# Two more expert halves kept in a soft-MoE kernel's load ring, and fewer idle turns in its second layer

### What does this kernel compute?

```python
# 1. attention inside hash buckets: 2 batches, 8 heads, 768 tokens, 64 wide
mask   = bucket(q) [:, None] == bucket(k) [None, :]
scores = where(mask, scale * q @ k.T, -1e9)
x      = (exp(scores - max) / (sum + 1e-9)) @ v          # -> (1536, 512)
# 2. soft mixture of experts: 8 experts x 4 slots
logits = x @ phi                                          # (1536, 32)
slot_input = softmax_over_tokens(logits).T @ x            # (32, 512)
for e in range(8):                                        # w1 (512,1024), w2 (1024,512)
    slot_out[e] = relu(slot_input[e] @ w1[e]) @ w2[e]
x = softmax_over_slots(logits) @ slot_out
# 3. feed-forward layer, 2048 wide
h = x @ w_in
out = (h - tanh(h)) @ w_out
```

### What was edited?

1. `dynamic_dma_scratch_size` of the build is set to 512 bytes of a partition, and `base` falls from 16512 to 640.
2. The 15,872 bytes, together with the 512 of `sit` (which moves over the dead `dd`), hold `ring_n`, two more places. `OWN` becomes 13, so halves 0 to 12 are loaded during the attention. `region_a` and everything behind it keep their addresses, since 16512 + 512 = 640 + 16384. The ring has 20 places and 3 in `ring_x`.
3. Halves 23 to 31, not 21 to 31, take a second turn. The wait of the last one for `l2_done` 1 goes, since place 16 isn't used twice.
4. Halves 24 to 27 now lie where `win` goes, and each quarter waits for its own half: `l2_done` 9, 10, 11, 12. `wo_high(4..7)` waits for `l2_done` 8 (before: 6), `foldr` for 5 (before: 3).
5. Idle turns: `keep_warm(6)` ahead of halves 30 and 31, in place of `keep_warm(8)` ahead of 27 to 31.

```diff
-OWN = 11
+RUN = 11
+OWN = RUN + 2
 RING = OWN + 7
+DMA_ROOM = 512
...
-    base = 16512
+    base = DMA_ROOM + 128
...
-    sit = sb("sit", [P, KT, SLOTS])
+    ring_n = sb("ring_n", [P, OWN - RUN, KT, 512])
...
-    ring = sb("ring", [P, OWN, KT, 512])
+    ring = sb("ring", [P, RUN, KT, 512])
...
+    sit = nc.alloc_sbuf_tensor_at("sit", [P, KT, SLOTS], F32, offset=region_lg)
...
-    slot = ([ring[:, n] for n in range(OWN)] + [ring_b0[:, 0]] + [ring_b1[:, n] for n in range(RING - OWN - 1)]
-            + [ring_x[:, n] for n in range(3)])
-    second_turn = [3, 6, 7, 8, 9, 11, 12, 13, 14, 15, 16]
+    slot = ([ring[:, n] for n in range(RUN)] + [ring_n[:, n] for n in range(OWN - RUN)] + [ring_b0[:, 0]]
+            + [ring_b1[:, n] for n in range(RING - OWN - 1)] + [ring_x[:, n] for n in range(3)])
+    second_turn = [3, 6, 7, 8, 9, 11, 12, 13, 14]
...
-                elif n == XS + 13:
-                    sp.wait_ge(l2_done, 1)
...
             def load_win(n):
+                sp.wait_ge(l2_done, 9 + n)
...
-            sp.wait_ge(l2_done, 10)
             for n in range(4):
                 load_win(n)
...
-            act.wait_ge(l2_done, 6)
+            act.wait_ge(l2_done, 8)
...
-            dve.wait_ge(l2_done, 3)
+            dve.wait_ge(l2_done, 5)
...
-                    if m >= 27:
-                        keep_warm(8)
+                    if m >= 30:
+                        keep_warm(6)
...
-    nc = bacc.Bacc("TRN2", target_bir_lowering=False, num_devices=1)
+    nc = bacc.Bacc("TRN2", target_bir_lowering=False, num_devices=1, dynamic_dma_scratch_size=DMA_ROOM)
```

### What does the profiler show before the change?

The page is one execution under the profiler, slowest core; times in us unless marked ns, Lnnn a source line. Parts: engine busy times, 40 slices in busy tenths (PEclk is TensorE's granted clock), DMA queues, the critical chain, the costliest instruction groups (busy, mean ns, idle before and its releaser), DMA issues.

```text
span 464.4 us, 9844 instructions
## 1 busy us (share of the span) xinstructions
PE 452.2 (97%) x3551; PEld 362.9 (78%) x3551; DVE 341.2 (73%) x778; ACT 352.5 (76%) x676; POOL 161.1 (35%) x230
## 2 busy tenths in 40 slices
PE   8999999999999999999999999889999999999996
PEld 7788888898887988988998433465788888888885
DVE  3777777677677678677674468068999899979991
ACT  6787888878878778788774254068999999999961
POOL 4242452524506335155000010015455445535430
PEclk9999999999999999999999999998999999999999
DMA  8228237184281651722907999950000200020002
GB/s 306 81 47 320 79 87 301 45 279 130 66 323 37 217 190 45 240 61 83 404 4 289 379 428 418 422 239 1 1 1 0 91 2 1 1 90 0 3 0 92
DMA packets 17473, 67.38 MB, mean 145 GB/s; under 512 B 2705, under 2 KB 4625, under 8 KB 12305
## 3 DMA queue, kind: packets, MB, share of 16 engines
q1 hardware_dynamic: 17200, 66.60, 39.6%
q10 hardware_dynamic: 224, 0.16, 0.1%
HBM read 58.09 MB, written 3.15 MB: 132 GB/s over the span
## 4 chain that ended last, share of the span: by engine, by line
PE 91%; DMA 4%; DVE 2%; ACT 1%; issue 1%; POOL 0%; DVEq 0%; ACTq 0%; POOLq 0%
PE b L979 15%; PE b L964 13%; PE b L1162 10%; PE b L1164 9%; PE b L1163 9%; PE b L951 9%; PE b L952 7%; DMA ring_b<-in_w 4%; PE b L1085 3%; PE b L934 3%; PE b L1149 2%; PE b L997 2%; PE b L1021 1%; PE b L1001 1%; PE b L1041 1%; PE b L1188 1%
## 5 line engine op out<-in xcount | busy, mean ns | idle before, releaser
L715 DVE TENSOR_REDUCE st<-b 128x1 f32<-128x768 f32 x96 | 91.4, 952 | 58.0 <-PE b L952 57.9
L443 POOL TENSOR_TENSOR uu<-uu,sq 128x256 f32<-128x256 f32 x94 | 69.7, 763 | 110.0 <-ACT uu L579 110.0
L486 ACT ACTIVATE probs<-b,st 128x768 f32<-128x768 f32 x96 | 94.9, 988 | 11.2 <-DVE st L718 7.9
L497 ACT ACTIVATE pt<-b 128x512 f32<-128x512 f32 x96 | 56.8, 592 | 36.4 <-PE b L964 36.4
L964 PE MATMUL b<-const,probs 128*128 128x128 f32 x576 | 78.8, 273 | 0.0
L1162 PE MATMUL b<-woh,gh 128*128 128x512 f32 x192 | 75.9, 396 | 0.0
L1163 PE MATMUL b<-wol,gh 128*128 128x512 f32 x192 | 75.2, 392 | 0.0
L951 PE MATMUL b<-qk 96*128 96x384 f32 x192 | 74.1, 386 | 0.8 <-ACT probs L486 0.5
L964 PEld LDWEIGHTS b<-const,probs 128*128 128x128 f32 x576 | 66.6, 141 | 5.5 <-DVE pt L727 0.3
L404 POOL TENSOR_TENSOR qk<-raw,qk 64x256 fp32r<-64x256 f32 x48 | 33.8, 727 | 99.4 <-ACT qk L456 99.4
L952 PE MATMUL b<-qk 128*128 128x384 f32 x192 | 65.3, 340 | 0.0
(11 more groups left out here) (130 smaller groups left out, 788.7 us busy)
## 6 DMA issues: line engine op xcount, KB each, us to landing
ring<-in_w SPq DMA_DIRECT2D x16, 1024.0 KB, 9.3
ring_b<-in_w SPq DMA_DIRECT2D x13, 1024.0 KB, 11.1
raw<-in_k SPq DMA_DIRECT2D x16, 384.0 KB, 4.2
raw<-in_q SPq DMA_DIRECT2D x16, 384.0 KB, 4.8
wo_raw<-in_w_out SPq DMA_DIRECT2D x4, 1024.0 KB, 8.0
win<-in_w_in SPq DMA_DIRECT2D x4, 1024.0 KB, 17.0
ring_x<-in_w SPq DMA_DIRECT2D x3, 1024.0 KB, 9.8
out_tiles<-ost SPq DMA_DIRECT2D x12, 256.0 KB, 2.8
```

Source lines behind the costliest of these rows:

```text
L443: ins = pool.tensor_tensor(uu[:, r, cols], uu[:, r, cols], sq[:, r, cols], ALU.mult)
L486: act.activation(probs[:, h].rearrange("p (a n) -> p a n", a=2), score[h][:, :].rearrange("p (a n) -> p a n", a=2)[:, :, 0:HALF], ACT.Exp, ...
L497: act.activation(pt[:, n % 2, h, 0:PT_A], turned(u)[:, 0:PT_A], ACT.Copy).then_inc(pt_a, 1)
L715: dve.tensor_reduce(neg, score[h][:, :].rearrange("p (a n) -> p a n", a=2)[:, :, 0:HALF], AX.XY, ALU.max, negate=True).then_inc(max_done, 1)
```

### What were the times without the change?

| | us |
|---|---|
| median of 3 runs | 465.26 (465.11 to 465.29) |
| the profiled execution, its own time | 466.24 |
| its span, first to last instruction | 464.4 |
| layer 1, first product to last | 262.7 to 277.8 |
| layer 2, first product to last | 280.7 to 302.0 |
| first product of the feed-forward stage | 304.2 |

### What was expected?

The prediction took the number of halves streamed from the slot inputs to half 31 as the bound, then a chain of small steps and TensorE. Other terms were 0: 465.26 - 4.98 = 460.28 us, range 458.3 to 462.6.

### Faster or slower?

New time over old: 0.9897, so faster.

| | before | changed |
|---|---|---|
| median, us | 465.19 (464.33 to 465.29, 4 runs) | 459.86 (459.78 to 461.37, 4 runs) |
| ratio | | 0.9897, 95% interval 0.9874 to 0.9921 |
| profiled execution, its own time | 466.24 | 459.83 |
| its span | 464.4 | 457.9 |
| first group of layer 2 | 280.66 | 280.66 |

The changed kernel is 5.3 us faster by the medians and 4.8 by the ratio. The forecast was 460.28 us, 4.98 less than the median then known, and a range of 458.3 to 462.6.

A forecast was written before the change was run, and what follows sets the result against it.

The forecast's parts named there:

- Two halves fewer in the stream: Layer 2: 12 halves instead of 14 between slot inputs and half 31, 2.49 us each, gain 4.98 us.
- The stream stays full: Slot inputs to half 31: 10 us of stock, then `win` quarters, leave no hole in the transfers; cost none.
- TensorE can take the halves: End of layer 2: TensorE asks for half 31 at 295.23, waits 0.75 us; the transfer is still last.
- Behind half 31: Half 31's group to first feed-forward product: 3.24 us, unchanged; first `win` quarter still lands 0.8 us before use.
- The waits that move: Layer 2: `wo_high(4..7)` and `foldr` slip about 1.5 us under six us of cover; no cost.
- The attention: Pair 7: half 11 ahead of `v`, half 12 ahead of `w_out`; cost taken as 0, at most 2.5 us.
- The clock: Feed-forward pause: 3.4 us at the lower clock cost 1.7 us; taken as unchanged, bounds 1.7 less or more.
- rival (a): Feed-forward pause no longer lowers the clock, or does so at a cheaper place: about 1.5 us less, 458.8; chance 0.17.
- The 358 GB/s of the Trainium skill: HBM to SBUF rate against 420 measured: a half 2.93 us, two 5.86, cut to 5.73 by TensorE.

The follow-up runs named there:

- one half alone: Changed kernel with one new place in the low room instead of two: 462.64 us beside 466.49 for the kernel before, ratio 0.9926.
- `win` at once: Changed kernel with all four quarters of `w_in` behind `l2_done` 12, not 9, 10, 11 and 12: 460.3 us, ratio 0.988 to the kernel before.
- The filled kernels: Kernel before and changed kernel, each with ten idle turns in the feed-forward stage's pause: 464.95 and 461.15 us, ratios 0.9983 and 0.9896 to before.

### Why was the prediction right?

**Two halves fewer in the stream:** predicted 4.98 us. The one pair of profiles gives 5.44, the table 4.9, and one half alone 2.0 to 2.9. The mechanism and the size hold; the 0.46 us that half 31 came earlier than 295.98 is of the size by which it varies between executions.

**The stream stays full:** right, 418 GB/s to 302.5. The stock of halves and quarters was there: even a single wait at `l2_done` 12 cost nothing.

**TensorE can take the halves:** right, but closer than I had it. I had TensorE asking for half 31 at 295.23 and waiting 0.75 us. In the profiled execution it was ready at 295.42 and waited 0.1; in others with the same turns it waited up to 0.6 in front of its product, or, with `win` at once, not at all. With the turns of before TensorE was last, but half 31 came 18.7 us behind the start of layer 2, at 299.3 on the time of the first profile, not the 298.8 of my working. I had counted only the turns and left out the 0.1 us that a group takes longer when turns follow it (0.97 against 0.861 in my own rows), which gives most of the difference.

**Behind half 31:** 3.24 us predicted to the first product, 3.25 measured, with the quarter of `win` 0.8 us ahead.

**The waits that move:** `wo_high` at 287.80 for 287.5, `foldr` at 290.88 for about 291.3, hidden by 5.56 us of idle DVE.

**The attention:** cost 0, as taken.

**The clock:** this was the step left open, taken as unchanged and bounded by 1.7 either way. In the profiled executions it did change, and the fall was worth 1.0, not 1.7. The working took TensorE's loss for the span's, on the ground that the chain is TensorE's own behind the pause; but VectorE was busy 3.21 of those 3.4 us. Without the fall the next hidden product of the changed kernel waits for it instead:

```profile
310.93 0.51 PE L1150 MATMUL b<-cst,wst 128*128 128x512 f32 x1 [0.28 <-DVE gg L878]
```

That wait of 0.28 us is one part of the 0.7 by which the loss is smaller; the rest I haven't traced. By the counts, before had the fall in about half of its executions (26 of 56), so its absence is worth some 0.5 us on average: 4.9 + 0.5 = 5.4 beside 5.3 and 5.0 measured. The filled kernels would give the clock up to 1 us and the halves 4.0, so the split is good to about half a microsecond. Forecast and rival (a) both hold a part of the result; the forecast lies 0.4 us above the measured median, about what it left out at the clock. The profiled pair makes the clock look larger, since before had a fall there: the span should have been 459.4 and was 457.95, of which 0.46 is the earlier half 31 and 0.97 the fall that did not come. Why the pause, the same 1.5 us, takes the clock down in some executions and not in others, and in fewer of the changed kernel's, was not settled.

**The 358 GB/s of the Trainium skill** ("SBUF — State Buffer", section "Summary: rules for kernel authors") would have made a half worth 2.93 us and two of them 5.86; the runs give 2.5 and 4.9, and 409 to 421 GB/s in the full windows of all the profiles between 265 us and the end of layer 2.

### What carries over to other kernels?

When a stage waits for a stream that is full, count the transfers between the last thing that gates the stream and the last one that is needed: each that can be moved ahead of the gate is worth its landing interval, until the engine that consumes them becomes last. Look then at what fills the engine's waits: idle turns that cost nothing while it waits become the bound as soon as the data come early, and both edits are needed together. Price a clock fall by what the span loses, with the next busy engine in mind, not by what the matrix engine loses.

### What did the runs show of the hardware?

- After a pause of TensorE of 1.5 us the granted clock was 0.50 for 3.4 us in the profile of the kernel before. By the mean clock 26 of 56 executions of that program had a fall; with ten transposes in the pause, 0 of 12. A fall cost 1.0 us of the span.
- In layer 2 of the kernel before with fewer turns, TensorE was busy 2.77 of 5 us, with no single wait over 1.42 us, and then ran at 0.52 from 296 to 302.5.
- A reserve of 512 bytes instead of 16384 for dynamic transfers changed nothing measurable (ratio 0.9994) for 66.6 MB issued from SP.
- The same program began layer 2 at 280.6 or 1.2 us later, in both kernels, as the clock came to its upper level near 5 us or near 10 us. So single executions of one kernel differ by more than the 0.2% that medians resolve.
